# One wide lane comparison of a router, made as twelve narrow ones

**Trace summary.** One profiled execution on the slowest core, in us unless ns is written; L12 is line 12 of the kernel. 1 busy time (PEld: TensorE's weight loads), 2 busy tenths in 40 slices (PEclk: granted clock), 3 DMA queues, 4 the chain that ended last, 5 costly groups with the idle time before them and its releaser, 6 DMA issues.

```text
span 930.3 us, 16761 instructions
## 1 busy us (share of the span) xinstructions
PE 841.4 (90%) x4655; PEld 706.8 (76%) x4656; DVE 535.6 (58%) x978; ACT 374.3 (40%) x630; POOL 568.4 (61%) x383
## 2 busy tenths in 40 slices
PE   4899999999994599999999999999945799999994
PEld 4688888888883488888888888888733578888883
DVE  5888888888885545554454444554417344445551
ACT  2877878778783321321111201111444023443110
POOL 7576675766712788965434434445880887998474
PEclk9999999999997699999999999999967799999998
DMA  7643535344696666854434334345681766676422
GB/s 162 169 116 89 135 104 129 94 136 131 267 413 225 189 231 233 259 182 169 135 119 152 130 130 135 136 135 167 194 271 69 164 211 193 227 242 205 127 99 104
DMA packets 78354, 157.63 MB, mean 169 GB/s; under 512 B 27892, under 2 KB 28660, under 8 KB 75638
## 3 DMA queue, kind: packets, MB, share of 16 engines
q1 hardware_dynamic: 44886, 68.13, 23.9%
q10 hardware_dynamic: 26624, 67.12, 22.4%
q0 software_dynamic: 6816, 22.04, 7.3%
HBM read 107.92 MB, written 49.33 MB: 169 GB/s over the span
## 4 chain that ended last, share of the span: by engine, by line
PE 76%; POOL 9%; issue 5%; DVE 4%; ACT 2%; DMA 2%; ACTq 0%; SPq 0%; POOLq 0%; DVEq 0%
PE banks L1484 15%; PE banks L1486 15%; PE banks L1485 15%; PE banks L1316 5%; POOL arena L807 4%; PE banks L1334 4%; PE banks L1335 4%; PE banks L1499 3%; PE banks L1307 3%; PE banks L1308 3%; PE banks L1284 3%; PE banks L1346 2%; PE banks L1473 2%; POOL tokens_and_shared L332 2%; ACT arena L915 1%
## 5 line engine op out<-in xcount | busy, mean ns | idle before, releaser
L807 POOL TENSOR_TENSOR arena<-raw_ring,arena 128x1024 fp32r<-128x1024 f32 x128 | 303.1, 2399 | 184.1 <-ACT arena L1002 183.4
L1002 ACT ACTIVATE arena<-raw_ring 128x1024 fp32r<-128x1024 f32 x128 | 133.6, 1058 | 408.0 <-PE banks L1486 207.0
L1484 PE MATMUL banks<-arena,split_x 128*128 x352 | 142.8, 406 | 5.3 <-DVE split_x L516 4.4
L1484 PE MATMUL banks<-arena,split_h 128*128 x352 | 141.2, 401 | 3.6 <-DVE split_h L549 3.3
L1486 PE MATMUL banks<-arena,split_x 128*128 x352 | 139.9, 397 | 0.0
L1485 PE MATMUL banks<-arena,split_x 128*128 x352 | 139.5, 396 | 0.0
L1486 PE MATMUL banks<-arena,split_h 128*128 x352 | 137.3, 390 | 0.0
L1485 PE MATMUL banks<-arena,split_h 128*128 x352 | 136.9, 389 | 0.0
L522 DVE TENSOR_SCALAR tokens_and_shared<-banks 128x512 f32<-128x512 f32 x88 | 60.5, 689 | 106.4 <-PE banks L1486 106.4
L1156 DVE TENSOR_TENSOR arena<-banks,arena 128x384 fp32r<-128x384 f32 x192 | 99.0, 542 | 20.3 <-ACT arena L930 20.3
L1150 DVE TENSOR_REDUCE top<-banks 128x1 f32<-128x768 f32 x96 | 91.0, 948 | 20.3 <-PE banks L1308 19.5
(11 more groups left out here) (206 smaller groups left out, 1397.2 us busy)
## 6 DMA issues: line engine op xcount, KB each, us to landing
raw_ring<-in_moe_w ACTq DMA_DIRECT2D x128, 512.0 KB, 4.0
tokens_and_shared<-rows_by_slot SPq DMA_DIRECT2D x38, 256.0 KB, 3.5
rows_by_slot<-arena SPq DMA_DIRECT2D x8, 1024.0 KB
raw_ring<-in_q SPq DMA_DIRECT2D x40, 192.0 KB, 3.6
raw_ring<-in_k SPq DMA_DIRECT2D x40, 192.0 KB, 4.0
results_by_slot<-tokens_and_shared SPq DMA_DIRECT2D x29, 256.0 KB, 3.5
rows_by_slot<-arena SPq DMA_DIRECT2D x5, 1028.0 KB
results_by_slot<-arena SPq DMA_DIRECT2D x5, 1024.0 KB
```

The lines of the kernel that those rows point to most:

```text
L807: gp.tensor_tensor(arena[:, lo:lo + PIECE], ring[:, slot * PIECE:(slot + 1) * PIECE], arena[:, hi:hi + PIECE].bitcast(F32), ALU.subtract). ...
L1002: act.activation(arena[:, hi:hi + PIECE], ring[:, slot * PIECE:(slot + 1) * PIECE], ACT.Copy).then_inc(w_high, 1)
L1484: pe.matmul(out_ap, left[:, 0, tile], hi, start=(b == 0), stop=False)
```

**Timings so far.**

| what | kernel before |
|---|---|
| median time | 932.22 us |
| the profiled execution's own time, and its span | 932.25 us, 930.3 us |
| TensorE matmul busy | 841.4 us (90%) |
| VectorE busy | 535.6 us (58%), 978 instructions |
| GpSimd busy | 568.4 us (61%) |
| chain that ended last, by engine | PE 76%, POOL 9%, issue 5%, DVE 4% |
| L381, the wide comparison | 3 instructions, 5.3 us in all, mean 1754 ns |
| first L381 of each route starts | 301.87 us and 717.01 us |

**Computes.**

```python
def _moe_ref(x, w_gate, w_noise, noise, w1, w2):
    ...
    top2 = np.argpartition(-noisy_logits, 2, axis=1)[:, :2]
    ...
    for e in range(E):
        for k in range(2):
            mask = top2[:, k] == e
            ...
            h = np.maximum(x[mask] @ w1[e], 0.0)
            out[mask] += top2_w[mask, k, None] * (h @ w2[e])

def _moe2_ref(x, w_gate, w1, w2, capacity):
    ...
    expert_idx = np.argmax(logits, axis=1)
    ...
    for i in range(N):
        e = expert_idx[i]
        if counts[e] < capacity:
            disp[e, counts[e]] = x[i]
            ...
    h = np.maximum(np.einsum('ecd,edf->ecf', disp, w1), 0.0)
    y = np.einsum('ecf,efd->ecd', h, w2)
    ...
        if keep[i]:
            out[i] = gate_w[i] * y[expert_idx[i], pos[i]]
```

**Modification.** The comparison of 128 x 1536 elements, in which both operands are stretched by broadcasts, becomes twelve instructions on 128 x 128 elements. Each compares `count_row` (bf16, in SBUF) with one number per partition, taken from `lanes` (float32, in PSUM). Each of the twelve increments `spread_ready`, and TensorE waits for a block of it before that block's matmul. What is computed stays the same. The change holds in both routes, so 3 instructions become 36.

```diff
--- before.py
+++ after.py
@@ -378,9 +378,9 @@
                 link(dve.scalar_tensor_tensor(out=lanes, in0=tiles_of, scalar=-float(P), in1=from_sbuf,
                                               op0=ALU.mult, op1=ALU.add))
                 for c in range(2 - s):
-                    dve.tensor_tensor(spread[c], lanes[:, c * NT:(c + 1) * NT].unsqueeze(2).to_broadcast([P, NT, P]),
-                                      count_row[:, :].unsqueeze(1).to_broadcast([P, NT, P]),
-                                      ALU.is_equal).then_inc(z.spread_ready, 1)
+                    for b in range(NT):
+                        dve.tensor_scalar(spread[c][:, b, :], count_row[:, :], lanes[:, c * NT + b:c * NT + b + 1], None,
+                                          ALU.is_equal).then_inc(z.spread_ready, 1)
                     if c == 0:
                         link(dve.tensor_tensor(in_tile[:, 0:both, 0:FIRSTS[s]], tiles_of.unsqueeze(2).to_broadcast(each),
                                                ramp[:, 0:FIRSTS[s]].unsqueeze(1).to_broadcast(each), ALU.is_equal))
@@ -1450,8 +1450,8 @@
                 ahead = FIRSTS[s]
                 pe.wait_ge(z.columns_ready, 1)
                 for c in range(2 - s):
-                    pe.wait_ge(z.spread_ready, c + 1)
                     for b in range(NT):
+                        pe.wait_ge(z.spread_ready, c * NT + b + 1)
                         mm = pe.matmul(picks[:, 0:ahead].rearrange("p n c -> p (n c)"), spread[c][:, b, :],
                                        id_columns[:, c * NT + b, 0:ahead].rearrange("p n c -> p (n c)"),
                                        start=(c == 0 and b == 0), stop=(c == 1 - s and b == NT - 1))
```

**After the run.** Change in run time: +0.31%.

The changed kernel took 934.72 us, the median of 12 runs (933.02 to 936.17); the kernel before, run beside it, took 931.85 us (12 runs, 930.06 to 934.56). The ratio is 1.0031, with a 95% interval of 1.0020 to 1.0041: 1.9 to 3.8 us slower. A second measurement on another occasion gave 1.0023 (1.0006 to 1.0039).

The account below looks back on a forecast made before the run. Bound by latency in the routes: three sets losing 1.5 to 2.4 us, less about 0.35 us given back, net about 1.5 us slower (0.15%). Predicted 933.5 us, 8 times in 10 between 930.3 and 936.2.

Parts of the forecast that it names:

- What bounds the place: Routes: latency of VectorE's small steps, TensorE's sum, GpSimd's first gather; comparison changes reach the end nearly in full, three times.
- Twelve instructions cost 2.2 to 2.5 us, 0.5 to 0.8 more than the wide one: Comparison on VectorE: twelve narrow instructions at 0.18 to 0.21 us each, against 1.67 us for the wide one.
- The fixed part: Each narrow comparison: about 0.14 us an instruction before columns count, including its number per partition.
- the 0.3 to 0.55 ns that I allowed: Cost per column of a narrow comparison; 128 columns were to add 0.04 to 0.07 us.
- Three sets lose alike, whatever runs beside them: All three comparison sets in the two routes: 0.5 to 0.8 us lost three times, 1.5 to 2.4 us together.
- 0.35 us given back by the waits block by block: First route: TensorE has one matmul, not all twelve (0.51 us), behind the last comparison; about 0.35 us gained.
- The strongest way to the other side: Comparisons: hidden number fetch, full-speed bf16, twelve take about 1.3 us; kernel ends 1.4 us earlier, at 930.8; no separate chance.

**Why the prediction was right in direction, and short of the wait for GpSimd.**

The changed kernel took 934.72 us against 931.85, 2.9 us more (1.9 to 3.8); 933.5 us was predicted, 1.5 us above 932, with a range of 930.3 to 936.2. The main cause of the slowdown is one that the prediction didn't have: the narrow comparisons of the first set can't proceed while GpSimd subtracts weights in SBUF. The second of them is 2.39 us long in place of 0.25, beside the subtraction of 301.28 to 303.64 us, and the first, which meets the end of the subtraction before it, 0.40 us. Together they make up 2.3 us of the 3.2 us that the two routes took more.

- *What bounds the place.* VectorE's small steps, TensorE's sum and GpSimd's gathers in a row, so that a loss in the comparison reaches the end nearly in full. This held for the medians: the routes grew by 2.90 and 0.27 us, and the time by 2.9 us in one measurement and 1.8 us in a second. It can't be read from a single profile: from the first `pick_i` to the second took anything from 410.9 to 414.6 us in twelve profiles of the kernels tried here, in no order that follows the change, with waits for a loaded tile and stretches at half the granted clock in some. Nor did it hold for each kernel: with only the first set narrow the route grew by 2.6 us and the time by 4.7 and 4.0 us in two measurements, and why is open.
- *Twelve instructions cost 2.2 to 2.5 us, 0.5 to 0.8 more than the wide one.* Too much: without a collision they take 2.00 us, 0.33 more than the wide one's 1.67. The fixed part was right, 0.133 us measured from 64 and 128 columns against 0.14 taken, of which the number per partition is 0.064 us (the constant in its place brought the starts from 0.167 to 0.103 us apart). A column costs 0.26 ns, just under the 0.3 to 0.55 ns that I allowed. (That range came from a float32 operation of 768 columns in 0.62 us, which is 0.81 ns a column and not under 0.8.)
- *Three sets lose alike, whatever runs beside them.* This is the step that failed. The second set and the one of the second route lost 0.33 us each, the first 2.63 us (4.38 us against 1.75, measured from its start to that of the next step on the chain). With the first set wide again and the others narrow, no narrow comparison was longer than 0.286 us and the time was that of the kernel before (ratio 1.0000, 0.9985 to 1.0014). When GpSimd's fourth subtraction was moved behind the first set, the long comparison moved with it into the second. With the source as float32 in PSUM none was long. I had looked at what VectorE does and not at what GpSimd does in the same microseconds, and the wide form, whose lanes lie in PSUM, gave no hint.
- *0.35 us given back by the waits block by block.* Mis-sized: it is 0.06 us, by the gap to the sum of the picks, which is 0.61 us with them and 0.67 us when TensorE waits for a whole set. The matmuls had been hidden almost wholly behind three small VectorE instructions (L445 to L447) that stand in front of that sum in program order. I did see this for the second route and forgot to look for it in the first.
- *The strongest way to the other side*, a number per partition whose fetch is hidden, so that an instruction costs 0.11 us, did not come true: the number costs 0.064 us in every instruction. Without it the starts were 0.103 us apart.

The terms of the prediction alone, put right, give 3 x 0.33 - 0.06 = 0.9 us; the comparisons that wait for GpSimd add the other 2.3. That the forecast of 1.5 us came within 1.4 us of the measured 2.9 is partly luck: a loss of 0.5 to 0.8 us a set, taken too high, stood in for part of a wait that was not in the sum.

**What to carry to other kernels.**

Cutting a wide broadcast into pieces with a number per partition pays only if each piece has enough columns to cover its fixed cost: here 128 columns took 0.033 us of work and 0.133 us of everything else, 0.064 us of that for the number. Before an operation is moved to a form whose tensors all lie in SBUF, look at what GpSimd does in the same stretch: an instruction that is as long as GpSimd's beside it, among many short ones of the same line, is a wait that no list of waits shows, so read the longest of a group and not its mean. The comparison became faster with its layout turned, so that all operands are 16-bit in SBUF and contiguous in the innermost dimension (1.00 us a set in place of 1.67; no run separates the type, the memory and the layout). The best kernel did that for two of the three sets and left the first wide, with an operand in PSUM, where GpSimd is at work; that kernel was 0.2% faster than the one before in both of its measurements.

**What the runs showed of the hardware that was not expected.**

- A comparison of two tensors in SBUF collided with GpSimd's subtraction as one with a single source did: 2.57 us in place of 0.42. The Trainium skill, "SBUF — State Buffer", section "Who interferes with whom", says the same of a VectorE instruction with two SBUF inputs beside a GpSimd instruction that reads SBUF; the trace agrees. GpSimd's subtraction was itself longer there, 2.53 us against 2.34; it had begun (at 301.46) while the comparison before, on record from 301.25, was under way. That may be a wait in the other direction; no run tests it.
- Every narrow comparison from SBUF that met a subtraction was held, and in a fixed way. In the eight profiles whose first set was narrow and read SBUF, its first comparison took 0.37 to 0.49 us in place of 0.25 or less and ended 0.04 to 0.06 us behind the third subtraction; the long one ended 0.04 to 0.06 us behind the fourth.
- The last part of a subtraction's record holds nobody. A comparison alone takes 0.25 us and a held one ends about 0.05 us behind the record, so it is let go about 0.2 us before the record ends (an estimate from these figures). One that began 0.23 us before the end took 0.286 us, and a two-tensor comparison of 512 columns that began 0.12 us before the end took its usual 0.42 us.
- The same kernel can run with or without a wait of TensorE of up to 1.9 us for the first tile loaded from the list, at 379 to 387 us, and with or without a stretch at half the granted clock behind it. Of the kernel with only the first set narrow one profile had a granted clock of 0.50 from 385 to 388 us behind a wait of 1.7 us, and the other 1.00 with no such wait. Such a stretch is as large as the effect that this study is about.
